# Power-of-two scales from sums of squares by a ones-matmul, a wider gate product between row tiles, and wide norm sums

**Trace summary.** How to read it: one execution, slowest core, us unless ns; L and a number is a source line. 1 busy time by engine, 2 the same in 40 slices (tenths; PEclk the granted TensorE clock), 3 DMA queues, 4 the chain that set the end, 5 groups by cost and what they waited for, 6 DMA issues and landing times.

```text
span 1482.2 us, 29239 instructions
## 1 busy us (share of the span) xinstructions
PE 1265.5 (85%) x10275; PEld 1017.0 (69%) x10275; DVE 974.9 (66%) x2672; ACT 521.6 (35%) x1146; POOL 386.0 (26%) x418
## 2 busy tenths in 40 slices
PE   7795897439899999999999724879999999999997
PEld 6683795338687888888888613556667585767676
DVE  5689536867666667766655577867787868773222
ACT  4545214413344444444443301313233323323443
POOL 5414324631111111111111102122232231423331
PEclk9997658869999999999999955979999999998999
DMA  8694735242445544654511002112031212132110
GB/s 291 226 389 174 297 119 207 102 132 88 156 158 185 184 160 161 198 194 150 178 34 48 24 6 87 72 30 95 27 107 34 96 44 86 51 98 87 42 48 25
DMA packets 59705, 181.19 MB, mean 122 GB/s; under 512 B 8656, under 2 KB 22864, under 8 KB 56496
## 3 DMA queue, kind: packets, MB, share of 16 engines
q1 hardware_dynamic: 41328, 136.72, 26.7%
q0 software_dynamic: 11472, 31.24, 6.5%
q10 hardware_dynamic: 6768, 11.36, 2.1%
HBM read 128.38 MB, written 50.91 MB: 121 GB/s over the span
## 4 chain that ended last, share of the span: by engine, by line
PE 48%; DVE 17%; issue 8%; ACT 3%; POOL 2%; DMA 1%; ACTq 0%; POOLq 0%; SPq 0%; DVEq 0%
PE bank L942 12%; PE bank L860 11%; PE bank L881 10%; PE bank L924 8%; PE bank L956 3%; DVE W L1768 2%; DVE arena L1566 2%; DVE arena L1743 2%; PE bank L966 1%; DVE arena L1524 1%; DVE arena L1245 1%; PE bank L847 1%; PE bank L909 1%; ACT arena L1132 1%; POOL arena L1952 1%
## 5 line engine op out<-in xcount | busy, mean ns | idle before, releaser
L860 PE MATMUL bank<-arena,W 128*128 128x256 f16 (+1 forms) x2256 | 248.8, 270 | 29.3 <-DVE arena L1492 29.3
L860 PEld LDWEIGHTS bank<-arena,W 128*128 x2256 | 211.0, 100 | 63.7 <-issue 34.4
L881 PE MATMUL bank<-W,arena 128*128 x2064 | 239.7, 276 | 0.0
L942 PE MATMUL bank<-W 128*128 128x256 f16 (+1 forms) x1920 | 236.1, 281 | 2.5 <-DVE W L1768 2.5
L924 PE MATMUL bank<-W 128*128 128x512 f16 (+1 forms) x1152 | 223.6, 347 | 1.7 <-DVE W L1768 1.2
L881 PEld LDWEIGHTS bank<-W,arena 128*128 128x128 f16 x2064 | 201.3, 98 | 29.9
L942 PEld LDWEIGHTS bank<-W 128*128 128x128 f16 (+1 forms) x1920 | 189.3, 104 | 26.0 <-DVE W L1768 2.7
L1768 DVE SCALAR_TENSOR_TENSOR W<-bank,W 128x512 f16<-128x512 f32 (+1 forms) x192 | 110.7, 592 | 115.4 <-ACT W L1168 115.0
L1524 DVE SCALAR_TENSOR_TENSOR arena<-bank,arena 128x512 f16<-128x512 f32 (+1 forms) x188 | 116.2, 640 | 101.6 <-ACT arena L1103 101.5
L1976 POOL DMA_INDIRECT out<-arena,W x80 | 84.1, 1051 | 324.5 <-ACT arena L1177 309.8
L924 PEld LDWEIGHTS bank<-W 128*128 128x128 f16 x1152 | 108.5, 99 | 81.8 <-issue 6.6
(11 more groups left out here) (280 smaller groups left out, 1611.4 us busy)
## 6 DMA issues: line engine op xcount, KB each, us to landing
arena<-w SPq DMA_DIRECT2D x64, 512.0 KB, 4.4
w_halves<-arena SPq DMA_DIRECT2D x32, 512.0 KB, 5.2
W<-w_halves SPq DMA_DIRECT2D x8, 2048.0 KB, 9.0
W<-w SPq DMA_DIRECT2D x6, 2048.0 KB, 11.9
arena<-rows_by_expert SPq DMA_DIRECT2D x39, 258.0 KB, 4.1
rows_mixed<-arena ACTq DMA_DIRECT2D x39, 258.0 KB, 4.1
arena<-vT SPq DMA_DIRECT2D x9, 1024.0 KB, 6.3
W<-q SPq DMA_DIRECT2D x14, 640.0 KB, 4.4
```

Source lines behind the costliest of these rows:

```text
L860: m = e.matmul(bank[c // 2][:, (c % 2) * 2 * P:(c % 2) * 2 * P + n], expert_w(i, wl * KC * FF + k_ * FF + c * P, P), x16[:, (xl * KC + k_) ...
L881: m = e.matmul(y_bank(i, t)[:, 0:CE], h[:, a:a + P], expert_w(i, W2H + (2 * c + wl) * CE, CE), start=(c == 0 and wl == 0 and hl == 0), sto ...
L942: m = e.matmul(yb[0:rows, 0:C], h2[:, a:a + rows], wb[:, 2 * HW + (2 * c + wl) * C:2 * HW + (2 * c + wl + 1) * C], start=(c == 0 and hl == ...
```

**Old kernel.**

- median of 3 runs: 1481.35 us (1476.38 to 1482.89)
- the profiled execution's own time: 1483.88 us
- its span in the profile: 1482.2 us, mean granted clock 0.907
- TensorE busy: 1265.5 us (85%)
- VectorE busy: 974.9 us (66%)
- ScalarE busy: 521.6 us (35%)
- GpSimd busy: 386.0 us (26%)

**Reference program.**

```python
qn = q / (np.linalg.norm(q, axis=1, keepdims=True) + 1e-06)
kn = k / (np.linalg.norm(k, axis=1, keepdims=True) + 1e-06)
a = softmax(kn.transpose(0, 2, 1) @ qn / tau)        # 256 x 256 per batch
x = (v @ a).reshape(10112, 256)
# first mixture
logits = x @ w_gate; e_idx = argmax(logits, axis=1)
for e in range(8):
    h = np.maximum(x[mask_e] @ w1[e], 0.0)
    out[mask_e] = gate_w * eom * (h @ w2[e])
# second mixture, on the first one's result
logits = x @ w_gate2                                  # each row goes to one expert, 1264 rows each
for e in range(8):
    out[rows_e] = np.maximum(x[rows_e] @ w1b[e], 0.0) @ w2b[e]
```

**Modification.** Scales no longer come from maxima but from sums of squares: ScalarE squares a quarter of the weights (scaled by 2^20) and adds up along the partition in the same instruction, a matmul with a matrix of ones adds the four sums over partitions, and VectorE takes the exponent's half. GpSimd's maxima over partitions are gone from both stages, as are VectorE's along partitions. In the second stage the pieces alternate (one square, one split) where four of a kind followed each other, and the ones-matmul stands after the fourth of eight column groups of a hidden layer; the first low half of rows is made ahead of the second item's scaling. The gate's matmuls have 128 columns (8 of weights, the rest zeros) where they had 8, their loads use two buffers, and each of the eight stands after a row tile of its own (36, 38, ... 50), where four each stood after tiles 37 and 43. The norms add whole chunks (1280 columns) and leave the sum over a chunk's five parts to the ones-matmul. Row tiles take turns in three banks of PSUM instead of four. From tile 33 on, one or two preparation steps follow a tile; during the second softmax none does.

```diff
-    due = {1: 0, 2: 1, 8: 2, 14: 3, 24: 4, 33: 5, 43: 6, 57: 7}
+    due = {1: 0, 2: 1, 8: 2, 14: 3, 24: 4, 35: 5, 39: 6, 53: 7}
...
+    gates = {36 + 2 * n: n for n in range(EX)}
...
-        if j % G == 1 and j > G or j == NT:
-            order.append(("place", (j - 2) // G, 0))
-        if j in (33, 37):
-            order.extend(("gload", (j - 33) + n, 0) for n in range(4))
+        if j % G == 3 and j > G or j == NT:
+            order.append(("place", (j - 4) // G, 0))
+        if j == 33:
+            order.extend(("gload", n, 0) for n in range(2))
+        if j in gates:
+            order.append(("gate", gates[j], 0))
+            if gates[j] + 2 < EX:
+                order.append(("gload", gates[j] + 2, 0))
...
-        if j in (37, 43):
-            order.extend(("gate", (0 if j == 37 else 4) + n, 0) for n in range(4))
...
-        if j >= 4:
+        for _ in range(0 if j < 4 or quiet else 1 if j < 33 else 1 + j % 2):
             order.extend(prep.step())
...
     for e_ in range(EX):
-        steps += (tops[e_ + 1] if e_ + 1 < EX else []) + lows[e_]
+        for n in range(4):
+            steps += (tops[e_ + 1][n:n + 1] if e_ + 1 < EX else []) + lows[e_][n:n + 1]
...
     def tensor_program(e):
+        def weights_sum(moe, e_):
+
+            e.wait_ge(s_top, 4 * (moe * EX + e_ + 1))
+            if e_:
+
+                e.wait_ge(s_scale[moe], e_)
+            e.matmul(wsums(moe, e_), ones_f[:, :], weight_cols(moe, e_)[0], start=True, stop=True).then_inc(s_wsum[moe], 1)
...
-                e.matmul(nq, ones_f[:, :], acc_q, start=True, stop=True)
...
+                for j in range(J):
+                    m = e.matmul(nq, ones_f[:, :], acc_q[:, j * C:(j + 1) * C], start=(j == 0), stop=(j == J - 1))
...
-                        m = e.matmul(bank[2][:, (n * FC + c) * EX:(n * FC + c + 1) * EX],
-                                     g_buf[n % 4][:, k_ * FF + c * P:k_ * FF + (c + 1) * P],
-                                     wg2_sb[:, k_ * EX:(k_ + 1) * EX], start=(k_ == 0), stop=(k_ == KC - 1))
+
+                        m = e.matmul(bank[2][:, (n * FC + c) * EX:min((n * FC + c) * EX + P, 512)],
+                                     g_buf[n % 2][:, k_ * FF + c * P:k_ * FF + (c + 1) * P],
+                                     wg2_wide[:, k_ * P:k_ * P + min(P, 512 - (n * FC + c) * EX)], start=(k_ == 0),
+                                     stop=(k_ == KC - 1))
...
                     m.then_inc(s_hid, 1)
+                for s_, kind, e_, q in prep_of(i - 1) if c == 3 else ():
+                    if (kind, q) == ("top", 3):
+                        weights_sum(1, e_)
...
+    def squared(e, moe, e_, n, raw, out):
+
+        done = 4 * (moe * EX + e_) + n
+        if moe == 0 and n == 0:
+            e.wait_ge(t_w[e_], 16)
+        if done:
+            e.wait_ge(s_top, done)
+        e.activation(out, raw, ACT.Square, scale=2.0 ** W_SQ,
+                     accum_out=weight_cols(moe, e_)[0][:, n:n + 1]).then_inc(s_top, 1)
...
+            elif kind == "top":
+                squared(e, 0, n, s, raw1[n][:, s % 2 * (HW // 2) + s // 2 * HW:][:, 0:HW // 2], squares)
...
             for s_, kind, e_, n in prep_of(i):
-                if kind == "low":
+                if kind == "top":
+                    e.wait_ge(t_raw2[s_ % RAW], 16 * (s_ // RAW + 1))
+                    squared(e, 1, e_, n, raw2[s_ % RAW], raw2[s_ % RAW])
+                else:
...
-                m = e.tensor_reduce(out=tops[:, n:n + 1], in_=raw1[e_][:, i * HW + a:i * HW + b], axis=AX.X, op=ALU.max,
-                                    apply_absolute_value=True)
...
-                    if nj > 1:
-                        e.wait_ge(s_dve, own.n)
-                        e.tensor_reduce(out=norm_part[:, i * C:(i + 1) * C],
-                                        in_=sq_buf[i][:, 0:nj * C].rearrange("p (j c) -> p c j", j=nj), axis=AX.X,
-                                        op=ALU.add).then_inc(s_free, 1)
...
+                    e.tensor_tensor(out=acc, in0=acc, in1=sq_buf[i][0:rows, 0:nj * C], op=ALU.add).then_inc(
+                        s_ksum_v if i else s_qsum, 1)
...
         rows_scaled(0)
+        rows_low(0)
         rows_scaled(1)
-        rows_low(0)
...
+                    for s_, kind, e_, q in prep_of(i - 1) if f == 2 else ():
+                        if (kind, q) == ("top", 3):
+                            weights(1, "scales", e_, 0)
...
-            elif kind == "gtop":
-                e.wait_ge(s_gtop, 1)
-                e.partition_all_reduce(g_top[:, :], g_top[:, :], P, RMAX).then_inc(s_gmax, 1)
-            elif kind == "top" and s == 3:
-                all_max(n)
...
-        for i in range(NI + 1):
-            for s_, kind, e_, n in prep_of(i - 1):
-                if (kind, n) == ("top", 3):
-                    tops = weight_cols(1, e_)[0]
-                    e.wait_ge(s_prep, s_ + 1)
-                    e.partition_all_reduce(tops, tops, P, RMAX).then_inc(s_allmax[1], 1)
```

More of the change, by code:

```diff
@@ L33 @@
 WS = HALVES // 2
-RMAX = bass.bass_isa.ReduceOp.max
 TINY = 1e-30
@@ L39 @@
 PHASES = EX - 1
-W_TOP, X_TOP = 3, 2
+X_TOP = 2
+W_SQ, W_UP, W_DOWN = 20, 217, 37
 Y_UP, Y_DOWN = 196, 58
@@ L116, in step @@
             else:
-                self.now = [("scales", e_, 0)] + [("low", e_, n) for n in range(4)]
+                self.now = [("wsum", e_, 0), ("scales", e_, 0)] + [("low", e_, n) for n in range(4)]
         return [self.now.pop(0)] if self.now else []
 def first_stage():
-    due = {1: 0, 2: 1, 8: 2, 14: 3, 24: 4, 33: 5, 43: 6, 57: 7}
+    due = {1: 0, 2: 1, 8: 2, 14: 3, 24: 4, 35: 5, 39: 6, 53: 7}
     prep = Pieces([(k, int(n)) for k, n in (s.split() for s in (
@@ L132, in chunk, with tile @@
             order.append(("load", n + RING, 0))
-    def tile(j):
+    def tile(j, quiet=False):
         if j < NT:
@@ L140, in tile @@
                 order.append(("v", j // G + 2, 0))
-        if j % G == 1 and j > G or j == NT:
-            order.append(("place", (j - 2) // G, 0))
-        if j in (33, 37):
-            order.extend(("gload", (j - 33) + n, 0) for n in range(4))
-        if j == 47:
+        if j % G == 3 and j > G or j == NT:
[6 more added lines that the diff above has]
+                order.append(("gload", gates[j] + 2, 0))
+        if j == 53:
             order.append(("gtop", 0, 0))
-        if j == 51:
+        if j == 56:
+            order.append(("gsum", 0, 0))
             order.append(("gscale", 0, 0))
-        if j in (37, 43):
-            order.extend(("gate", (0 if j == 37 else 4) + n, 0) for n in range(4))
         if j in due:
@@ L176, in first_stage @@
         order.append(("soft", 1, s))
-        tile(j)
+        tile(j, quiet=True)
         j += 1
@@ L400, in program @@
     wg2_sb = sb("wg2_sb", [P, KC * EX])
+    wg2_wide = sb("wg2_wide", [P, KC * P])
     tau_sb = sb("tau_sb", [P, 1])
@@ L412, in program @@
     qk_buf = [r.take(2 * J * C) for _ in range(RING)]
-    sq_buf = [r.take(J * C) for _ in range(2)]
-    norm_acc = r.take(BATCH * 2 * C)
-    norm_part = r.take(2 * C)
+    norm_acc = [r.take(J * C) for _ in range(2)]
     rq = r.take(C)
@@ L425, in program @@
                                                r.take(G), r.take(G * EX))
+    squares = r.take(HW // 2, BF16)
+    sq_buf = [arena[:, VT0 - WE + i * J * C:VT0 - WE + (i + 1) * J * C] for i in range(2)]
     v_buf = [arena[:, VT0 + i * KC * G * P:VT0 + (i + 1) * KC * G * P] for i in range(2)]
@@ L430, in program @@
     slot1 = sb("slot1", [P, XG * G], U32)
-    g_buf = [W[:, p_ * WS + i * KC * FF:p_ * WS + (i + 1) * KC * FF] for p_ in (7, 5) for i in range(2)]
+    g_buf = [W[:, p_ * WS + i * KC * FF:p_ * WS + (i + 1) * KC * FF] for p_ in (PLACE5,) for i in range(2)]
     g_scaled = aT
@@ L627, in weight_cols, with wsums @@
         return wtop[:, 2 * c0:2 * c0 + 4], wmax[:, c0:c0 + 2], wscale[:, c0:c0 + 2], wexpo[:, c0:c0 + 2]
+    def wsums(moe, e_):
+        if moe == 2:
+            return bank[3][:, 0:EX]
+        c0 = (moe * EX + e_) * 4
+        return bank[7][:, c0:c0 + 4]
     def x_parts(j):
@@ L631, in x_parts @@
         return [(0, P, 0)] if t0 + P <= N else [(0, P, 1)] if t0 >= N else [(0, N - t0, 0), (N - t0, P, 1)]
-    x_bank = (bank[0], bank[1], bank[6], bank[7])
+    x_bank = (bank[0], bank[1], bank[6])
+    sums = lambda n: n + 1 - (n // PER_B + 1)
+    KP, PB = sums(POOL_SUMS - 1), PER_B - 1
     def group_view(t, n):
@@ L642, in program @@
     low_n = lambda s_: sum(kind == "low" for kind, _, _ in prep[:s_])
+    top_n = lambda s_: sum(kind == "top" for kind, _, _ in prep[:s_])
     order2 = second_stage()
@@ L674, in sync_program @@
             elif kind == "gload":
-                if n < 4:
+                if n < 2:
                     e.wait_ge(s_fold, BATCH * KC)
                 else:
-                    e.wait_ge(s_gate_ps, n - 3)
-                e.dma_start(g_buf[n % 4], w2t[n]).then_inc(t_g[n % 4], 16)
+                    e.wait_ge(s_gate_ps, n - 1)
```

(131 more changed lines are left out.)

75 lines of the change are left out of this document (38 added, 37 removed).

**Predicted.** It took the gate's low-clock TensorE stretch and VectorE to limit the first stage, and GpSimd's pauses with late rows to delay the second. Gains of 35 us (15 + 20) and 13 us sum to 48: 1433 us, range 1403 to 1463.

**Outcome.** Change in run time: -2.7%.

The kernel after takes 1438.41 us (median of 4 runs, 1436.28 to 1445.06), the kernel before on the same chip 1479.01 us: a ratio of 0.9731, 95% interval 0.9695 to 0.9766. The profiled execution took 1438.48 us with a span of 1436.8 us; the span before was 1482.2 us, so 45.4 us are to be found between the two traces.

What follows compares the result with a forecast made beforehand.

Steps and rivals of the forecast that it cites:

- The gate, forecast 15 us: First stage: 128-column gate matmuls between row tiles fall from 50.5 to 35 us near clock 0.8, covering other engines' work.
- VectorE's work and the norms, forecast 20 us: First stage: VectorE, the limit from 280 to 300 us, loses maxima and strided norm reductions, together giving 20 us.
- ScalarE "has room" for the squares: First stage: ScalarE, busy 7.3 of 20 us, can take squares of about 1.16 us each.
- The forecast's way to slower: ScalarE's 32 squares limit the first stage, second-stage sums hold TensorE 40 us: about 1492 us; chance of slower 0.05.
- The second stage, forecast a net 13 us: First expert layer: GpSimd's pauses and TensorE's 29.3 us waits go, a new 16 us wait comes; net gain 13 us.
- GpSimd's pauses of 58.8 us: Second stage: eight GpSimd pauses ahead of the subtraction after a maximum over partitions, 58.8 us, were to go.
- TensorE's waits of 29.3 us for late rows: Second stage: TensorE's 29.3 us of waiting for rows that ScalarE turns late were to go.
- The new wait of TensorE for the last square: Second stage: mid hidden layer, TensorE waits eight times for a square queued behind ScalarE's row scaling, 2 us each, 16 us.

**Why the prediction was right, and where it was right for the wrong reason.**

The main cause of the measured outcome, 1479.0 to 1438.4 us, is two things of about equal size. In the first stage it is the gate: with only the gate's part changed (its matmuls widened from 8 to 128 columns and put between row tiles, with the loads and steps that go with them), the first expert layer began at 297.1 us instead of 318.5, and the whole change begins it at 298.2. In the second stage it is the end of GpSimd's maxima over partitions: with eight of them put back, unread, the time was 1477.9 us, and the second stage took 545.4 us instead of 505.4 (527.1 before the change).

The forecast, 1433 us in a range from 1403 to 1463, held the time. Its sum was 48 us; the medians differ by 40.6 us, the two profiles by 45.4 us. Its terms were not right.

- **The gate, forecast 15 us: right in cause, too small.** The step was that wider matmuls between row tiles "should meet a clock nearer 0.8, an estimate of 35 us". The gate's matmuls did take 33.8 us, at a clock of 0.92 over the stretch. But the gate's part alone moved the start of the expert layer by 318.5 - 297.1 = 21.4 us. The gate's matmuls alone were busy for 30.0 us in that kernel, 20.5 less than before. What the sum left out is the row tiles in between, which meet the same clock: over the stage they were busy for 97.2 us before and 91.4 after. With the gate 8 columns wide at the new places, a row-tile matmul took 616 ns in that stretch instead of 445, the clock was 0.57 instead of 0.92, and the layer began 26.4 us later than with 128. Putting the whole gate back to its old place, buffers and width cost 33.7 us, so most of the gate's gain is the width, and the clock is what changed with it. The step also wanted the gate to cover other engines' work; that is not shown: VectorE was busy for 18.8 of the 50 us from 165 to 215 us before and 19.1 after. Wide matmuls at the old places were not run.
- **VectorE's work and the norms, forecast 20 us: the step that failed.** It said of VectorE that it was busy for 17.4 of 20 us from 280 to 300 us and that "there it is the limit". With the 32 maxima along partitions put back on VectorE as extra work, the first expert layer began only 1.6 us later, and with all of VectorE's old work in place and only the gate changed it began at 297.1 us. The stretch was misread: the last row tile began at 287.0 us before, and after it VectorE builds the table of tiles while the chain that ended last runs through GpSimd's scatters (back to back from 284.9 to 307.8 us), their landing and the first load of rows. After the change the same tail takes as long: 31.2 us from the last row tile to the first expert layer, 31.5 before. A busy engine in the last stretch was not the one waited for. The norms' part was not run by itself. The first row tile came at 82.4 us instead of 77.0, but at 81.4 us in the kernel with the old norms and only the gate changed, so that mark shows no gain from the norms and does not price them.
- **ScalarE "has room" for the squares: partly wrong.** With the squares cut to a quarter of their columns the layer began 7.9 us earlier, at 290.3 us. The forecast's way to slower had the squares, ahead of ScalarE's copies of rows, become the first stage's limit; this is that at a small scale. The kernel with everything but the gate changed began its expert layer at 331.9 us, 13.4 us later than before. The squares may be part of that, but they were not shortened in that kernel, and how the 13.4 us come about stays open.
- **The second stage, forecast a net 13 us: right in cause, the terms mis-sized.** GpSimd's pauses of 58.8 us around the maxima were to go, and with them TensorE's waits of 29.3 us for late rows. That was right: the waits fell to 3.5 us. The new wait of TensorE for the last square was put at 2 us in eight places, 16 us; it is 9.3 us, 1.2 in each. And the hidden matmuls, slower after a wait (7.08 us for a layer instead of 5.24, at a granted clock of 0.76 instead of 1.00, with the maxima put back), fell from 248.8 to 243.0 us, a term that the sum did not have. (29.3 - 3.5) + (248.8 - 243.0) - 9.3 = 22.3 us, against 21.7 measured.

The two errors, 20 us expected from VectorE that did not come, and 6 and 9 us too little from the gate and the second stage, nearly cancelled: that the sum came so close is luck.

**What to carry to other kernels.**

Look at TensorE's granted clock in a stretch of narrow matmuls even where the engine is busy all the time: here 16 times the columns at the same weights made the stretch shorter, for the neighbours too. Count an odd instruction on GpSimd by the pauses around it, not by its own length (0.39 us against pauses of 7.7 and 7.4 us), and follow the pause through the queues that stand behind it. Before an engine's busy share is called the limit, see in the chain of that very stretch whether anybody waits for it: VectorE was busy for 17.4 of 20 us, and 37.5 us of extra work on it, in the kernel after, cost 1.6 us.

**What the hardware showed that was not expected.**

TensorE, busy for 49.4 of 50 us with matmuls of 8 columns and row tiles between them, was granted a mean clock of 0.57; with 128 columns, busy for 46.2 of 50 us, it was granted 0.92. In the second stage before, a GpSimd maximum over partitions drew a pause of 7.7 us before it (mean of seven) and another of 7.4 us (mean of eight) before the next subtraction, while the cast between them started without one. With eight such maxima put back into the second stage, a hidden layer that followed a wait took 7.08 us instead of 5.24, at a granted clock of 0.76 instead of 1.00.
